# The preceding tile's theta product, cut in two around the values product of this tile

**Profiler page.** How to read it: one execution, slowest core, us unless ns; L and a number is a source line. 1 busy time by engine, 2 the same in 40 slices (tenths; PEclk the granted TensorE clock), 3 DMA queues, 4 the chain that set the end, 5 groups by cost and what they waited for, 6 DMA issues and landing times.

```text
span 713.6 us, 15843 instructions
## 1 busy us (share of the span) xinstructions
PE 690.7 (97%) x6600; PEld 645.4 (90%) x6600; DVE 468.0 (66%) x675; ACT 315.6 (44%) x462; POOL 220.9 (31%) x254
## 2 busy tenths in 40 slices
PE   4798999999999999999999999999999999999998
PEld 3577988888989898999998999989999899998998
DVE  3589646685545645365586858777697767977474
ACT  3568347886755366553442513134141341313400
POOL 1999301123453235518651211110211202022010
PEclk9999999999999999999999999999999999999999
DMA  8975155557654865459968687742768329591082
GB/s 336 356 261 191 67 170 190 187 170 222 199 188 138 271 208 165 138 187 335 398 248 315 256 294 251 250 171 77 273 218 274 124 88 318 181 314 61 14 302 88
DMA packets 57325, 151.56 MB, mean 212 GB/s; under 512 B 5424, under 2 KB 36912, under 8 KB 52784
## 3 DMA queue, kind: packets, MB, share of 16 engines
q1 hardware_dynamic: 43296, 79.90, 32.4%
q0 software_dynamic: 13968, 70.79, 28.3%
HBM read 113.58 MB, written 37.09 MB: 211 GB/s over the span
## 4 chain that ended last, share of the span: by engine, by line
PE 87%; ACT 3%; DVE 3%; DMA 3%; issue 2%; POOL 1%; DVEq 0%; ACTq 0%; POOLq 0%
PE ps L946 16%; PE ps L947 16%; PE ps L948 16%; PE ps L835 8%; PE ps L837 8%; PE ps L836 8%; PE ps L823 3%; PE ps L825 3%; PE ps L824 3%; PE ps L797 2%; PE ps L773 2%; DMA a_qk<-in_qk 1%; PE ps L808 1%; DMA w_stage<-in_tok 1%; PE ps L783 1%
## 5 line engine op out<-in xcount | busy, mean ns | idle before, releaser
L835 PE MATMUL ps<-tok_h,z_h 128*128 128x384 f32 x384 | 133.2, 347 | 2.8 <-DVE z_l L1173 2.4
L837 PE MATMUL ps<-tok_h,z_l 128*128 128x384 f32 x384 | 129.5, 337 | 0.0
L836 PE MATMUL ps<-tok_l,z_h 128*128 128x384 f32 x384 | 129.1, 336 | 0.0
L835 PEld LDWEIGHTS ps<-tok_h,z_h 128*128 128x128 f32 x384 | 72.6, 189 | 6.3 <-issue 3.2
L836 PEld LDWEIGHTS ps<-tok_l,z_h 128*128 128x128 f32 x384 | 72.7, 189 | 0.6
L837 PEld LDWEIGHTS ps<-tok_h,z_l 128*128 128x128 f32 x384 | 72.5, 189 | 0.0
L734 POOL DMA_DIRECT2D ring_w<-sg_dram x28 | 15.0, 537 | 145.5 <-PE ps L948 121.6
L948 PE MATMUL ps<-ring_w,v_op_l 128*128 128x384 f32 x168 | 56.1, 334 | 0.0
L946 PE MATMUL ps<-ring_w,v_op_h 128*128 128x384 f32 x168 | 56.1, 334 | 0.0
L947 PE MATMUL ps<-ring_w,v_op_h 128*128 128x384 f32 x168 | 56.1, 334 | 0.0
L1844 ACT ACTIVATE x_op_h<-hu 128x768 fp32r<-128x768 f32 x16 | 13.6, 848 | 84.5 <-DVE hu L1500 84.5
(11 more groups left out here) (167 smaller groups left out, 1765.2 us busy)
## 6 DMA issues: line engine op xcount, KB each, us to landing
ring_w<-sg_dram POOLq DMA_DIRECT2D x28, 1152.0 KB, 5.9
a_qk<-in_qk SPq DMA_DIRECT2D x24, 768.0 KB, 5.5
a_v<-in_v SPq DMA_DIRECT2D x24, 520.0 KB, 5.3
ring_w<-ch_dram POOLq DMA_DIRECT2D x21, 512.0 KB, 4.3
ring_w<-wo_dram POOLq DMA_DIRECT2D x16, 512.0 KB, 4.7
sg_dram<-ring_w SPq DMA_DIRECT2D x21, 384.0 KB, 8.1
u_o<-xT_dram SPq DMA_DIRECT2D x32, 192.0 KB, 3.8
uT_dram<-u_o SPq DMA_DIRECT2D x32, 192.0 KB, 3.9
```

The costliest lines, as they stand in the source:

```text
L835: nc.tensor.matmul(o, z_h[:, s, d], tk_h[:, w], start=(s == 0), stop=False)
L836: nc.tensor.matmul(o, z_h[:, s, d], tk_l[:, w], start=False, stop=False)
L837: last = nc.tensor.matmul(o, z_l[:, s, d], tk_h[:, w], start=False, stop=(s == 2 * TILES - 1))
```

**Timings so far.**

| What | Before |
|---|---|
| Time, median of 3 runs (lowest to highest) | 717.81 us (717.75 to 717.95) |
| The profiled execution's own time | 715.43 us |
| Its span in the trace | 713.6 us |
| TensorE busy | 690.7 us (97%) |
| VectorE, ScalarE, GpSimd busy | 468.0, 315.6, 220.9 us |
| Idle of TensorE before the mixing matmul of line 835 | 2.8 us, 2.4 of it for z_l of VectorE (L1173) |
| Chain that ended last, by engine | PE 87%, ACT 3%, DVE 3%, DMA 3%, issue 2% |

**Reference program.**

```python
# attention: chunks of 32 queries, each with 8 memory keys, 16 left, its own 32, 8 right
scores = scale * np.matmul(q_c, k_full.transpose(0, 1, 3, 2))
a = np.exp(scores - np.max(scores, axis=-1, keepdims=True))
a = a / (np.sum(a, axis=-1, keepdims=True) + 1e-09)
x[:, :, c_start:c_end] = np.matmul(a, v_full)          # the values product
# first layer, x as (4, 768, 512)
theta = x @ w_theta                                    # the theta product
zr, zi = x * np.cos(theta), x * np.sin(theta)
y = np.einsum('ts,bsd->btd', w_tok_r, zr) + np.einsum('ts,bsd->btd', w_tok_i, zi)
u = x + y
x = u + np.maximum(u @ w_ch, 0.0)
# second layer
h = gelu(x @ w_in); u, v = halves(h)
v_s = np.einsum('ts,bsd->btd', w_sg, layer_norm(v)) + b_sg
out = x + (u * v_s) @ w_out
```

**Modification.** The twelve matmuls of theta(n-1) are cut into two groups of six. The first six, with theta's waits, now stand between scores(n+1) and values(n); the other six stay behind values(n). In turn 1 the wait for the parts of the weight goes ahead of the values too. Only the opening loop (turns 0 to 6) is touched: the later calls of theta keep all four blocks.

```diff
-            def theta(n):
-                pe.wait_ge(xT_split, n + 1)
-                if n >= TILES:
-                    pe.wait_ge(rest_b, n)
-                elif n >= 2:
-                    pe.wait_ge(rest_b, n - 1)
+            def theta(n, chunks=range(DC)):
+                if 0 in chunks:
+                    pe.wait_ge(xT_split, n + 1)
+                    if n >= TILES:
+                        pe.wait_ge(rest_b, n)
+                    elif n >= 2:
+                        pe.wait_ge(rest_b, n - 1)
                 o = ps[:, h_bank(n), :]
                 x_h, x_l = xTh_of(n), xTl_of(n)
-                for c in range(DC):
+                for c in chunks:
...
-                last.then_inc(theta_ready, 1)
+                if DC - 1 in chunks:
+                    last.then_inc(theta_ready, 1)
...
             for n in range(TILES + 1):
                 transposes(n)
                 scores(n + 1)
+                if n == 1:
+                    pe.wait_ge(theta_split, THETAS)
+                if n:
+                    theta(n - 1, range(0, DC // 2))
                 values(n)
-                if n == 1:
-                    pe.wait_ge(theta_split, THETAS)
                 if n:
-                    theta(n - 1)
+                    theta(n - 1, range(DC // 2, DC))
                 transpose_x(n)
```

More of the change, by code:

```diff
@@ L857, in _ @@
                 scores(n + 1)
-                values(n)
                 if n == 1:
@@ L862, in _ @@
                 if n:
-                    theta(n - 1)
+                    theta(n - 1, range(0, DC // 2))
+                values(n)
+                if n:
+                    theta(n - 1, range(DC // 2, DC))
                 transpose_x(n)
```

**Forecast.** TensorE, nearly always busy, was taken to bound the opening loop's steady turns. Two to three turns at +1.3 us, less 1 to 2, plus perhaps 0.5 for the clock, gave about +2: 719.7 us, range 717.5 to 722.6.

**Effect.** New time over old: 1.0034, so close to no change.

| What | Before | After |
|---|---|---|
| Time, median (lowest to highest) of 6 runs each | 717.78 us (713.88 to 717.95) | 720.00 us (719.59 to 720.98) |
| Ratio after to before, 95% interval | | 1.0034 (1.0019 to 1.0049) |
| The profiled execution's own time | 715.43 us | 720.01 us |
| Its span | 713.6 us | 718.2 us |
| TensorE busy | 690.7 us | 689.5 us |

The kernel became slower by 2.2 us. The two traces differ by more, 4.6 us of span, because the profiled execution of before was 2.4 us quicker than the median of its kernel. Nearly all of the 4.6 us is there when the mixing has its last wait for z_l (4.55 us later).

The account below looks back on a forecast made before the run.

Parts of the forecast that it names:

- the ring: Opening loop, steady turns 4 to 6: a closed chain through TensorE and VectorE sums to 6.9 us, 1.3 over the present turn.
- What bounds the loop: Opening loop: a steady turn takes 5.58 us with TensorE nearly always busy, leaving almost no wait to cover.
- theta's three operations on VectorE: Opening loop, VectorE's work between the shift and the low part of x: put at 2.28 us.
- Turn 1: Opening loop: values wait behind the weight's parts, about 1 us, which a later wait for token weights should absorb.
- What turns 2 and 3 give back: Opening loop, turn 3: half of theta ahead of a 2.21 us gap in the values gives back 1 to 2 us.
- A lower clock in the new gaps: Opening loop: the new gaps perhaps lower the clock, adding 0.5 us.
- How it reaches the end: From theta's last matmul through sine, cosine and z to the first mixing matmuls: what delays the loop delays the end.

**Why the prediction was right.**

**The main cause.** The change puts half of theta(n-1), the product of the preceding tile, ahead of values(n), the attention product of this tile, and leaves the other half behind them. With that, TensorE and VectorE wait for each other in a ring: values; VectorE's normalisation and shift; its three operations on theta; the low part of x, which VectorE splits off and theta needs; half of theta; values. A turn, from one values product to the next, takes 7.53 us in the trace of the changed kernel, where it took 5.58 us before. The opening loop has three steady turns, 4 to 6. Halves in these three alone made the kernel take 720.00 us against 717.78 (ratio 1.0030, 1.0018 to 1.0042), as much as the whole change. The same with VectorE's shift and first theta operation moved ahead of the normalisation, which opens the ring, took 718.75 against 718.24 (1.0005, 0.9996 to 1.0014), and TensorE's waits for VectorE's and ScalarE's results in these turns fell from 2.3 to 0.7 us. VectorE's new order put into the kernel before was worth 0.11% (717.75 against 718.17; 0.9989, 0.9980 to 0.9999), with turns no shorter than 5.55 us; so some 0.8 of the 1.8 us that came back may be the order's own, and the rest alone is not clear of the noise. That halves in these turns cost the time is measured beyond the noise; that they cost it through the ring rests on this run together with the waits in the traces.

**What bounds the loop: right, but only half of it.** The prediction said that TensorE was nearly always busy in a steady turn, so that there was little to cover. In the trace before, TensorE has no wait in turns 4 to 6 up to the last theta. What the prediction leaves out is that VectorE had none there either, from 42.01 to 53.8 us: both engines were full, side by side. The ring lays part of VectorE's turn end to end with part of TensorE's.

**The ring: right in its path, too short.** The forecast was 6.9 us; the steps measured 7.53. The main term mis-sized is theta's three operations on VectorE, 2.67 us where 2.28 were taken from the earlier trace. The last of the three took 1.30 us in place of 0.86:

```profile
52.32 0.86 DVE L1157 TENSOR_SCALAR zf<-zf 128x512 f32<-128x512 f32 x1
```

This operation takes from 0.43 to 1.32 us in the opening loops of the two traces; what sets it stays open. The other steps were each 0.01 to 0.11 us longer than forecast. So a steady turn lost 1.95 us, not 1.3. In the changed kernel TensorE's 1.5 us of waits (1.04 for the low part of x, 0.46 for the probabilities) are most of it, and theta in two groups takes 0.21 us more from start to start (3.08 in place of 2.87). With the ring opened a turn was still 6.03 us, with 0.33 us of wait for the low part left in it.

**Turn 1: the failed step.** In turn 1 the values now stand behind the arriving parts of theta's weight. The prediction put about 1 us on that and let a later wait absorb it, so it added nothing to the sum. Theta's last matmul of turn 1 started at 25.67 us in place of 23.82, 1.85 us later. It was not all absorbed: with theta whole in turn 1 and halves in turns 2 to 6 the kernel took 718.77 us against 718.17 and did not differ from before (1.0001, 0.9986 to 1.0016), where halves in all turns gave 1.0034 (1.0019 to 1.0049). The difference is 0.33%, or 2.4 us. Halves in turn 1 alone gave 718.55 us against 717.78 (1.0014, 0.9998 to 1.0030), which does not tell 1 us from nothing; so how much turn 1 costs by itself stays open.

**What turns 2 and 3 give back: about the size forecast.** In the trace before, TensorE stood still for 2.21 us in the middle of the values of turn 3, for no reason that the profile shows. That gap became 0.59 us, and theta behind it, which had run at starts 0.43 us apart for nine matmuls, ran at 0.23: 3.1 us in two pieces in place of 4.45. Against that, a like gap in turn 2 grew from 1.00 to 1.82 us. That is 2.2 us back; 1 to 2 were forecast. But the ring's waits cost these turns too (0.33, 0.49 and 0.67 us): theta's last matmul came 1.85 us late in turn 1, 3.10 in turn 2 and 1.11 in turn 3, so the two turns together gained 0.7 us. The runs agree in sign: halves in turns 2 to 6 cost less (1.0001) than halves in turns 4 to 6 (1.0030).

**A lower clock in the new gaps: not in the steady turns of the changed kernel.** The prediction added 0.5 us for it. The granted clock after is 1.00 (2.4 GHz) from 30 to 64 us, and theta's matmuls start 0.23 us apart there. Turn 1 has the slow matmuls instead: their starts are 0.43 us apart up to 25.0 us after and up to 22.5 us before. After, the granted clock is 0.50 (1.2 GHz) from 15 to 25 us, behind waits of 1.26 and 0.60 us; the trace before shows 1.00 there, which does not fit its starts. Other runs do show what the forecast feared: with three of theta's four blocks ahead of the values, a wait of 1.77 us for the low part was followed by theta matmuls 0.43 us apart for 2.6 us, at a granted clock of 0.60 and less.

**How it reaches the end: right.** ScalarE's first table load for the sines starts at 59.49 us in place of 54.24, the last wait of the mixing for z_l ends 4.55 us later, and the span is 4.6 us longer.

**The total: near partly by luck.** The forecast was 719.7 us and the measured time 720.00. The prediction added 2.6 to 3.9 us for two to three steady turns, took off 1 to 2 for turn 3, added 0.5 for the clock and nothing for turn 1. By the ratios, turns 4 to 6 cost 0.30% (2.2 us), halves in turns 2 and 3 gave about 0.29% (2.1 us) back, and turn 1 cost 0.14 to 0.33% (1.0 to 2.4 us), if the effects simply add, which no run shows. The terms that were too high, the steady turns and the clock, made up for the turn that was put at nothing. In the traces theta's last matmul comes 6.53 us late, 5.4 us of it lost in turns 4 to 6, and 2.0 us of that is made up by the last wait for z_l; so turns that lost more than forecast did not count in full.

**What to carry to other kernels.**

Before an instruction is moved ahead on one engine, follow what it waits for through the other engine's fixed order, back to the instruction that it now precedes: if the path closes, the sum of its steps is a floor for the new turn, and it can be estimated from starts in the trace before (6.9 us here, where 7.53 was measured). Moving work into a wait pays only where the wait is; in turns with none, it only adds a dependence. When a ring is opened, look at what limits next: here another order on VectorE took away 3.8 us of waits in the changed kernel, while gaps that no engine explains grew by 3.3 us, and the time came down by no more than the noise. Tried in the three steady turns alone, the same order left 0.5 us of the 2.2.

**What was not expected of the hardware.**

TensorE has gaps inside runs of equal matmuls, for which the profile names no releaser. Many come at fixed distances in its program, not in time: in the changed kernel the gap that ends at 32.23 us and the one that ends at 39.82 us are 126 matmuls apart, each with its weight load, so 252 instructions; with VectorE's order altered those that end at 32.04, 40.01 and 47.22 us are 126 apart as well. All 29 such gaps from 14 to 64 us in the nine traces end 1.1 to 1.6 us after one 16 KB packet of the instruction queue has landed. The queue brings such packets without a gap too. Before, such a packet ran from 33.30 to 34.27 us, in the gap that ended at 35.78 us. The DMA queues of that stretch before, 33.3 to 34.3 us (packets, MB, and the time that the packets took as a share of 16 engines, which can pass 100%):

```profile
q0 software_dynamic: 106, 0.32, 108.6%
q8 instruction: 1, 0.02, 6.0%
```

So the gaps read as TensorE waiting for its next block of instructions, while 106 packets of another queue are moved in the same microsecond; no run was made to try it. The Trainium skill, "Runtime: NRT & Kernel Launch", section "Instruction fetch mechanics", says that instructions come in 16 KiB blocks of 256 over a DMA queue of their own, and that crossing a block is mostly hidden. The size agrees with the traces here: 252 counted instructions to a block, beside those that the profile does not count. The hiding does not, if the gaps are what they seem: they were up to 3.33 us long in these runs. They may also be a part of why one kernel's runs scatter by up to 7.5 us (714.67 to 722.15 for the changed kernel with VectorE's order altered); that is not shown. That the packets are late because data goes ahead of them in the DMA engines is argued from the overlap and was not tried.
